# The last 64 channels of two batches share one 128-column transpose, with high and low parts on the two halves of the partitions

**Profile.** How to read it: one execution, slowest core, us unless ns; L and a number is a source line. 1 busy time by engine, 2 the same in 40 slices (tenths; PEclk the granted TensorE clock), 3 DMA queues, 4 the chain that set the end, 5 groups by cost and what they waited for, 6 DMA issues and landing times.

```text
span 3116.8 us, 57002 instructions
## 1 busy us (share of the span) xinstructions
PE 3033.9 (97%) x17590; PEld 2870.7 (92%) x17590; DVE 2452.7 (79%) x4263; ACT 1323.3 (42%) x2474; POOL 1633.2 (52%) x1537
## 2 busy tenths in 40 slices
PE   6888999999999999999999999999999999999999
PEld 4666589989989999999999999999999999999999
DVE  8888677777788887878888787878878787887776
ACT  2223356666676343334333343433334343333443
POOL 7888036666776654544454454545545454552221
PEclk9999999999999999999999999999999999999999
DMA  7776833233334665656666665665666665665442
GB/s 243 275 275 215 296 122 119 102 110 120 112 113 146 233 238 202 237 213 234 224 225 227 213 239 207 239 225 213 233 220 229 214 239 213 222 233 170 130 151 65
DMA packets 213489, 618.46 MB, mean 198 GB/s; under 512 B 20324, under 2 KB 61540, under 8 KB 211236
## 3 DMA queue, kind: packets, MB, share of 16 engines
q1 hardware_dynamic: 202692, 593.85, 54.1%
q10 hardware_dynamic: 10640, 22.71, 2.4%
HBM read 399.82 MB, written 216.66 MB: 198 GB/s over the span
## 4 chain that ended last, share of the span: by engine, by line
PE 82%; POOLq 6%; DVE 4%; issue 3%; ACT 1%; POOL 1%; DMA 1%; DVEq 1%; ACTq 0%; SPq 0%
PE banks L1805 63%; PE banks L1621 10%; POOLq L1179 6%; PE banks L1738 4%; PE banks L1740 2%; PE banks L1697 1%; POOL head L1177 1%; PE banks L1882 1%; PE banks L1719 1%; PE banks L1721 1%; DVE hl L884 1%; DMA m_scr<-mst 1%; DVE angle L898 1%; ACT un L1440 0%; DVE wl L910 0%
## 5 line engine op out<-in xcount | busy, mean ns | idle before, releaser
L1805 PE MATMUL banks<-zh,wh 128*128 128x384 f32 x3828 | 1286.3, 336 | 7.5 <-DVE rbuf L978 3.7
L1805 PE MATMUL banks<-zh,wl 128*128 128x384 f32 x3828 | 1280.2, 334 | 0.0
L1805 PE MATMUL banks<-zl,wh 128*128 128x384 f32 x3828 | 1279.7, 334 | 0.0
L978 DVE TENSOR_TENSOR rbuf<-rbuf,banks 128x384 f32<-128x384 f32 x1161 | 642.3, 553 | 300.4 <-PE banks L1805 264.5
L1805 PEld LDWEIGHTS banks<-zh,wh 128*128 128x128 f32 x3828 | 719.4, 188 | 9.4 <-issue 4.6
L1805 PEld LDWEIGHTS banks<-zl,wh 128*128 128x128 f32 x3828 | 719.4, 188 | 0.0
L1805 PEld LDWEIGHTS banks<-zh,wl 128*128 128x128 f32 x3828 | 718.9, 188 | 0.0
L1212 POOL TENSOR_TENSOR wsum<-wraw 128x384 f32<-128x384 f32 x176 | 178.7, 1016 | 1019.0 <-DVE wl L910 893.0
L1426 ACT ACTIVATE wh<-wsum 128x384 fp32r<-128x384 f32 x704 | 370.9, 527 | 719.6 <-PE banks L1805 701.2
L1426 ACT ACTIVATE wh<-wraw 128x384 fp32r<-128x384 f32 x528 | 278.6, 528 | 501.1 <-PE banks L1805 501.1
L910 DVE TENSOR_TENSOR wl<-wsum,wh 128x384 fp32r<-128x384 f32 x664 | 452.4, 682 | 30.8 <-ACT wh L1426 1.6
(11 more groups left out here) (151 smaller groups left out, 4276.9 us busy)
## 6 DMA issues: line engine op xcount, KB each, us to landing
wraw<-w_pairs SPq DMA_DIRECT2D x176, 768.0 KB, 6.9
rbuf<-y_scr SPq DMA_DIRECT2D x175, 768.0 KB, 5.8
y_scr<-rbuf SPq DMA_DIRECT2D x159, 768.0 KB, 4.0
xin<-x_pad SPq DMA_DIRECT2D x22, 1728.0 KB, 8.3
z_scr<-zsc SPq DMA_DIRECT2D x33, 768.0 KB, 4.2
zraw<-z_scr SPq DMA_DIRECT2D x33, 768.0 KB, 7.6
x_scr<-x1s SPq DMA_DIRECT2D x22, 576.0 KB, 3.0
mbuf<-m_scr SPq DMA_DIRECT2D x33, 384.0 KB, 3.3
```

The lines of the kernel that those rows point to most:

```text
L978: dve.tensor_tensor(part, part, dst(k, i), ALU.add).then_inc(r_done, 1)
L1805: last = pe.matmul(dst, l[w][:, q, :], r[par][:, operand, q, :], start=starts and q == 0 and t == 0, stop=q == 2 and t == 2, skip_group_ch ...
```

**Timings so far.**

| what | before |
|---|---|
| median of 3 runs | 3118.69 us (3117.99 to 3120.23) |
| the profiled execution | 3118.56 us, span 3116.8 us |
| granted TensorE clock, mean | 0.994 |
| TensorE busy, whole span | 3033.9 us (97%) |
| VectorE / ScalarE / GpSimd busy | 79% / 42% / 52% |
| 700 to 830 us (stage C), 130 us | PE 130.00, DVE 100.54, ACT 87.08, POOL 88.26 us busy |
| 2800 to 2950 us (into stage E), 150 us | PE 150.00, DVE 108.69, ACT 59.84, POOL 43.25 us busy |
| transposes of `un`, of `x2s`, of `u3` | 264, 264 and 264, mean 272 ns each |
| all chain time by engine | PE 82% |

**Computes.**

```python
B, S, D = 4, 4224, 192
# stage A: x = convolution over 7 positions, softmax weights per head
# stage B: mixed = real(fft(fft(x, axis=1), axis=2))
u = x + mixed
un = (u - mu) / np.sqrt(var + 1e-06)            # mu, var over the 192 channels
x2 = u + np.maximum(un @ w_ch1, 0.0) @ w_ch2    # w_ch1 192x768, w_ch2 768x192
theta = x2 @ w_theta                            # 192x192
zr, zi = x2 * np.cos(theta), x2 * np.sin(theta)
y = w_tok_r @ zr + w_tok_i @ zi                 # 4224x4224 each, per batch
u3 = x2 + y
out = u3 + np.maximum(u3 @ w_ch, 0.0)           # w_ch 192x192
```

**Change tried.** The rests of two batches (64 channels each) are put side by side in a tile of their own (`un_rest`, `x2_rest`, `u3_rest`), and one 128x128 transpose takes both: the rest of the first batch lands on partitions 0 to 63, that of the second on 64 to 127. For each of the two, ScalarE writes the high part on one half of the partitions of `ur2`, `yr2` or `er`, and VectorE writes the low part on the other half. The rest weights now hold the high part on both halves (`w1hr`, `wthr`, `wchr`) and the low part on both halves (`w1lr`, `wtlr`, `wclr`). The number of products stays. Transposes go from 8 to 6 for each tile in `un` and `x2s`, and from 4 to 3 for each half tile in `u3`. An evacuation of the rest of 128x512 becomes two of 64x256 in stage C; one evacuation of 128x512 in stage E becomes one of 128x256 and two of 64x128.

```diff
@@ -188,13 +188,15 @@
         w1l = alloc(C, "w1l", [P, F], F32R)
-        w1s = alloc(C, "w1s", [P, F], F32R)
+        w1lr = alloc(C, "w1lr", [P, F], F32R)
         mbuf = alloc(C, "mbuf", [P, BD])
-        un = alloc(C, "un", [P, B, D + D2])
+        un = alloc(C, "un", [P, B, D])
+        un_rest = alloc(C, "un_rest", [P, B * D2])
+        w1hr = alloc(C, "w1hr", [P, F], F32R)
         uh1 = alloc(C, "uh1", [P, B * P], F32R)
         ul1 = alloc(C, "ul1", [P, B * P], F32R)
-        uh2 = alloc(C, "uh2", [P, B * P], F32R)
-        ul2 = alloc(C, "ul2", [P, B * P], F32R)
+        ur2 = alloc(C, "ur2", [P, B * P], F32R)
         w2s = alloc(C, "w2s", [P, HB, 2, D], F32R)
...
@@ -202,11 +204,11 @@
         hl = alloc(C, "hl", [P, HB, B * P], F32R)
-        x2s = alloc(C, "x2s", [P, B, D + D2])
+        x2s = alloc(C, "x2s", [P, B, D])
+        x2_rest = alloc(C, "x2_rest", [P, B * D2])
         yh1 = alloc(C, "yh1", [P, B * P], F32R)
         yl1 = alloc(C, "yl1", [P, B * P], F32R)
-        yh2 = alloc(C, "yh2", [P, B * P], F32R)
-        yl2 = alloc(C, "yl2", [P, B * P], F32R)
+        yr2 = alloc(C, "yr2", [P, B * P], F32R)
         theta = alloc(C, "theta", [P, BD])
...
@@ -331,6 +334,23 @@
         up_bank = (2, 3, 4, 5, 2, 3)
+        def rest_in(e):
+            return bank[1][D2 * e:D2 * e + D2, 0:2 * P].rearrange("p (j t) -> p j t", j=2)
+        def rest_out(t, e, low=0):
+            half_of = slice(0, D2) if e == low else slice(D2, P)
+            return t[half_of].rearrange("p (j e t) -> p j e t", j=2, e=2)[:, :, e, :]
+        def er_in(u, e):
+            return banks[D2 * e:D2 * e + D2, u % 2, 2 * P:3 * P]
+        def er_out(u, e, low=0):
+            return er[u % 2][slice(0, D2) if e == low else slice(D2, P), P * e:P * e + P]
...
@@ -884,9 +904,17 @@
+            def low_rest(t):
+                for e in range(2):
+                    last = dve.tensor_tensor(rest_out(t, e, 1), rest_in(e), f32(rest_out(t, e)), ALU.subtract)
+                return last
             def low_y(n, i):
                 dve.wait_ge(yh_ready, 2 * n - 1 + i)
-                dve.tensor_tensor((yl1, yl2)[i][:], bank[i][:], f32((yh1, yh2)[i][:]), ALU.subtract).then_inc(yl_ready, 1)
+                if i:
+                    low_rest(yr2).then_inc(yl_ready, 1)
+                else:
+                    dve.tensor_tensor(yl1[:], bank[0][:], f32(yh1[:]), ALU.subtract).then_inc(yl_ready, 1)
...
@@ -938,7 +966,7 @@
                 dve.tensor_tensor(ul1[:], bank[0][:], f32(uh1[:]), ALU.subtract)
-                dve.tensor_tensor(ul2[:], bank[1][:], f32(uh2[:]), ALU.subtract).then_inc(ul_ready, 1)
+                low_rest(ur2).then_inc(ul_ready, 1)
...
@@ -1086,7 +1114,10 @@
                 dve.wait_ge(eh_ready, number)
-                dve.tensor_tensor(el[u % 2][:], banks[:, u % 2, :], f32(eh[u % 2][:]), ALU.subtract).then_inc(el_ready, 1)
+                dve.tensor_tensor(el[u % 2][:], banks[:, u % 2, 0:2 * P], f32(eh[u % 2][:]), ALU.subtract)
+                for e in range(2):
+                    last = dve.tensor_tensor(er_out(u, e, 1), er_in(u, e), f32(er_out(u, e)), ALU.subtract)
+                last.then_inc(el_ready, 1)
...
@@ -1187,9 +1218,9 @@
-            for n, lo, raw, hi in ((1, w1l[:], w1_raw[:, 0], w1h[:]), (3, w1s[D2:P], w1_raw[D2:P, 1], w1t[D2:P]),
-                                   (4, w2s[:, :, 1], w2_raw[:], w2s[:, :, 0]), (5, wtl[:], wt_raw[:, 0], wth[:]),
-                                   (7, wts[D2:P], wt_raw[D2:P, 1], wtt[D2:P])):
+            for n, lo, raw, hi in ((1, w1l[:], w1_raw[:, 0], w1h[:]), (2, w1lr[:], w1_raw[:, 1], w1hr[:]),
+                                   (3, w2s[:, :, 1], w2_raw[:], w2s[:, :, 0]), (4, wtl[:], wt_raw[:, 0], wth[:]),
+                                   (5, wtlr[:], wt_raw[:, 1], wthr[:])):
                 pool.wait_ge(cwh_ready, n)
...
@@ -1348,13 +1379,11 @@
             high_c(w1h[:], w1_raw[:, 0])
-            high_c(w1s[0:D2], w1_raw[0:D2, 1])
             evac_a(NG - 1, 1)
-            high_c(w1t[D2:P], w1_raw[D2:P, 1])
+            high_c(w1hr[:], w1_raw[:, 1])
             high_c(w2s[:, :, 0], w2_raw[:])
             high_c(wth[:], wt_raw[:, 0])
-            high_c(wts[0:D2], wt_raw[0:D2, 1])
-            high_c(wtt[D2:P], wt_raw[D2:P, 1])
+            high_c(wthr[:], wt_raw[:, 1])
             evac_t(NG - 1, 0, 3)
...
@@ -1391,13 +1420,23 @@
-            def twice_x2(n):
+            def rest_of_x2(n):
                 act.wait_ge(x2_ready, n)
-                act.activation(x2s[:, :, D:D + D2], x2s[:, :, P:D], ACT.Copy).then_inc(x2_twice, 1)
+                wait(act, xt_ready, 2 * n - 2)
+                act.activation(x2_rest[:].rearrange("p (b r) -> p b r", b=B), x2s[:, :, P:D],
+                               ACT.Copy).then_inc(x2r_ready, 1)
+            def high_rest(t):
+                for e in range(2):
+                    last = act.activation(rest_out(t, e), rest_in(e), ACT.Copy)
+                return last
             def high_y(n, i):
                 act.wait_ge(xt_ready, 2 * n - 1 + i)
-                act.activation((yh1, yh2)[i][:], bank[i][:], ACT.Copy).then_inc(yh_ready, 1)
+                if i:
+                    high_rest(yr2).then_inc(yh_ready, 1)
+                else:
+                    act.activation(yh1[:], bank[0][:], ACT.Copy).then_inc(yh_ready, 1)
...
@@ -1441,14 +1480,16 @@
-            def twice_u(n):
+            def rest_of_u(n):
                 act.wait_ge(un_ready, n + 1)
-                act.activation(un[:, :, D:D + D2], un[:, :, P:D], ACT.Copy).then_inc(un_twice, 1)
+                wait(act, ut_ready, n)
+                act.activation(un_rest[:].rearrange("p (b r) -> p b r", b=B), un[:, :, P:D],
+                               ACT.Copy).then_inc(rest_ready, 1)
             def high_u(n):
                 act.wait_ge(ut_ready, n + 1)
                 act.activation(uh1[:], bank[0][:], ACT.Copy)
-                act.activation(uh2[:], bank[1][:], ACT.Copy).then_inc(uh_ready, 1)
+                high_rest(ur2).then_inc(uh_ready, 1)
...
@@ -1560,14 +1601,18 @@
                 wait(act, ep_ready, number - 2)
-                act.activation(eh[u % 2][:], banks[:, u % 2, :], ACT.Copy).then_inc(eh_ready, 1)
+                act.activation(eh[u % 2][:], banks[:, u % 2, 0:2 * P], ACT.Copy)
+                for e in range(2):
+                    last = act.activation(er_out(u, e), er_in(u, e), ACT.Copy)
+                last.then_inc(eh_ready, 1)
             def high_pair(p, u):
                 high_e(4 * p + (u + 1), u)
-            def twice_u3(t, h, number):
+            def rest_of_u3(k, h, number):
                 act.wait_ge(r_done, number + 2)
-                act.activation(t[:, 2 * h:2 * h + 2, D:D + D2], t[:, 2 * h:2 * h + 2, P:D], ACT.Copy).then_inc(u3_twice, 1)
+                act.activation(u3_rest[k][:, P * h:P * h + P].rearrange("p (b r) -> p b r", b=2),
+                               u3[k][:, 2 * h:2 * h + 2, P:D], ACT.Copy).then_inc(u3r_ready, 1)
...
@@ -1582,14 +1627,13 @@
                         act.wait_ge(ec_in, 48)
-                        for hi, lo in ((wch[:], wc_raw[:, 0]), (wcs[0:D2], wc_raw[0:D2, 1]),
-                                       (wct[D2:P], wc_raw[D2:P, 1])):
-                            act.activation(hi, lo, ACT.Copy).then_inc(ech_ready, 1)
+                        for hi, raw in ((wch[:], wc_raw[:, 0]), (wchr[:], wc_raw[:, 1])):
+                            act.activation(hi, raw, ACT.Copy).then_inc(ech_ready, 1)
                     if not first and i < 4:
                         high_pair(p - 1, i)
                     if i > 2:
                         j, h = QUARTERS[i - 3]
-                        twice_u3(u3[2 * (i4 % 2) + j], h, mixed(LAST, p, i))
+                        rest_of_u3(2 * (i4 % 2) + j, h, mixed(LAST, p, i))
...
@@ -1692,9 +1736,14 @@
-            def transposed(src, part):
+            def transposed(src):
                 for b in range(B):
-                    last = pe.transpose(bank[part][:, P * b:P * b + P], src[:, b, P * part:P * part + P], idn[:])
+                    last = pe.transpose(bank[0][:, P * b:P * b + P], src[:, b, 0:P], idn[:])
+                return last
+            def rest_transposed(src):
+                for j in range(2):
+                    last = pe.transpose(bank[1][:, P * j:P * j + P], src[:, P * j:P * j + P], idn[:])
                 return last
...
@@ -1730,7 +1779,7 @@
                 accumulate(bank[up_bank[k]][:], ((w1h[:, col], uh1[:]), (w1h[:, col], ul1[:]), (w1l[:, col], uh1[:]),
-                                                (w1s[:, col], uh2[:]), (w1s[:, col], ul2[:]))).then_inc(hp_ready, 1)
+                                                (w1hr[:, col], ur2[:]), (w1lr[:, col], ur2[:]))).then_inc(hp_ready, 1)
...
@@ -1742,8 +1791,8 @@
             def transpose_x2(n, i):
-                pe.wait_ge(x2_twice if i else x2_ready, n)
-                transposed(x2s, i).then_inc(xt_ready, 1)
```

(72 more changed lines are left out.)

**Estimate beforehand.** TensorE was taken to bound the kernel wherever the change acts: 198 transposes at 0.11 us save 21.8 us (14.5 in stage C, 7.3 in stage E), so 3118.7 - 21.8 + 1 = 3098 us, range 3094 to 3104 us.

**Effect.** About level: a run takes 0.21% less time than it did.

| what | before | after |
|---|---|---|
| median of 12 runs each | 3119.2 us | 3112.41 us (3109.85 to 3117.0) |
| ratio to before | | 0.9979, 95% interval 0.9972 to 0.9986 |
| the profiled execution | 3118.56 us, span 3116.8 us | 3111.19 us, span 3109.4 us |
| granted TensorE clock, mean | 0.994 | 0.993 |
| chain of the page: TensorE / VectorE | 82% / 4% | 73% / 10% |

What follows compares the result with a forecast made beforehand.

Steps and rivals of the forecast that it cites:

- 1 us at the end: Very end of the kernel: last half tiles go through transpose, split and product one after another; 1 us allowed as loss.
- the price of a transpose: TensorE's chain: a block of four transposes takes 0.44 us, so each one removed saves 0.11 us.
- 7.3 us: Stage E: 264 transposes become 198, and the 66 that go save 7.3 us.
- the slack of stage C: Stage C: last `hl` done at 707.76 us, used by TensorE at 708.89 us, leaving 1.13 us of slack.
- The term of the splits: Stage C: two instructions of 256 elements for one of 512, +0.2 us on ScalarE and VectorE per split rest.
- 14.5 us forecast for it: Stage C: 132 transposes fewer over 33 tiles, two each from `un` and `x2s` per tile, save 14.5 us.
- The forecast of the other side: Stage E: 64-partition instructions cost nearly 689 ns, VectorE bounds it, stage C loses its slack; near 3126 us; slower 0.03.

**Why the prediction was right in stage E and wrong in stage C.**

The change takes 198 transposes from TensorE (132 in the MLP stage C, 66 in the output stage E) and makes the splits into high and low parts longer on ScalarE and VectorE. I forecast that the time would fall by all of their 21.8 us, less 1 us at the end, to 3098 us. It fell by 6.8 us, to 3112.4 us. (A plain step of stage C is one in which no operands for the next stage are split; a z group is three steps near the stage's end in which they are.)

**The main cause.** In stage C the time of a step passed from TensorE to a loop through VectorE's and ScalarE's program order: reduce the angle (VectorE), sines, normalize, first relu (ScalarE), the low part `hl` of the hidden layer, the splits `yr` and `ur` of the transposed rests, the angle again (VectorE). One turn of it takes 17.55 us in the changed kernel, and the plain steps measured 17.56 us, although TensorE by itself needs only 17.34 us, against 17.80 us before. With the angle reduced ahead of the split of u, the same instructions in another order, the changed kernel took 3098.8 us: 13.6 us less. The same move in the kernel before gave no measurable gain (ratio 0.9994, 0.9985 to 1.0003). The longer splits are what closed the loop: with the same transposes dropped from stage C alone, the kernel took 3112.4 us with the old splits and 3120.3 us with the new ones.

**Right: the price of a transpose, and stage E.** I took 0.11 us each from the chain. Four less per step moved the plain step of stage C from 17.80 to 17.34 us wherever the loop was short enough (0.115 us each) and the step of stage E from 17.18 to 16.77 us (0.10 us each). With the change in stage E alone the kernel took 3113.9 us, 6.2 us less than the kernel before beside it, where I had forecast 7.3 us less 1 us at the end. The longer splits of stage E cost the step nothing. The tail after the last full step grew by 0.2 us, where I had allowed 1 us.

**Wrong: the slack of stage C.** I had read 1.13 us between the end of the last `hl` and its use by TensorE, "of which the change takes 0.44 us by fewer transposes and about 0.2 us by longer splits", and so put the loss in stage C at nothing. The term of the splits was mis-sized, twice over. The step holds two such splits, `yr` and `ur`, and I counted one. And each takes not 0.2 but 0.37 us: VectorE went from 0.60 us for one 128x512 instruction to 0.88 us for two of 64x256, and the instruction ahead of them from 0.53 to 0.62 us (0.61 to 0.69 us for the other pair). That makes 0.74 us, and 0.44 + 0.74 = 1.18 us is more than 1.13. The slack too was smaller than it looked at that one wait. Said of the loop: 17.55 - 0.74 = 16.8 us a turn before (an estimate), 1.0 us below TensorE's 17.80, and 17.55 us after, 0.21 us above TensorE's 17.34. I had added up lengths of single instructions; that neighbours no longer overlap shows only from start to start. With each split made in one 128x256 instruction (the placing of the parts left out) the kernel took 3098.3 us, so this term decided. With the change in stage C alone the kernel took 3120.3 us, no faster than before.

**Also wrong: the slack was taken as the same in all steps.** I read it in one plain step near 700 us. In the last nine or so steps the two engines also split operands for the next stage, and the chain of the kernel before, from 850 to 905 us, already ran round the loop with no TensorE line in it. Four transposes less per step were worth next to nothing there (54.7 us for three steps with the transposes dropped and the old splits kept, 54.9 us before), and the longer splits came at full price: 57.2 us, 2.3 us more for three steps. It is what 3 x 0.74 = 2.2 us would give. The whole stage, from the first `mlp_down` to the last, went from 575.4 to 574.2 us: 5.3 us less in 22 plain steps, 1.7 us less in the 13th step, 5.8 us more in the z groups. Of the 14.5 us forecast for it, 10.3 came with the transposes dropped and the old splits kept; so about 4 us was never to be had there, and about 9 us went to the longer splits (by single profiled executions, in which the 13th step alone differs by 1.9 us).

**The forecast of the other side** had VectorE bound stage E, with splits of 64 partitions as dear as the whole. It failed: 64x128 took 288 ns, not 689. (The step that I called about 16 us measures 17.18 us.) The harm was in stage C, which I had mentioned only as a consequence.

**The lost overlap.** In the changed kernel a split is two instructions on 64 partitions: the first reads the lower half and writes the upper, the second the reverse. The first began 0.62 us after the instruction ahead of it, and the pair took 0.89 us. With each instruction writing the half that it reads, it was 0.53 and 0.87 us; with two instructions over all 128 partitions, 0.53 and 0.65 us. This fits a rule that the Trainium skill states, as a model, in "VectorE: DVE Perf Modes", section "Two Vector instructions with no wait between them": a Vector instruction whose input or output starts in another group of 32 partitions than the last one in the same memory starts only when all earlier ones have finished. By that rule the three forms are held at three, two and no starts, and the trace agrees: the hold before the pair is there in the first form alone, and those within the pair and behind it in the first two. The page gives no price for a hold; here it is about 0.1 us (0.62 - 0.53 before the pair, 0.89 - 0.65 for the two others).

What stays open: the profiled execution also began stage C 2.4 us earlier and lost 2.1 us between the last `mlp_down` and stage E. Both differences are of the size by which they vary between kernels that share that code (the first `mlp_down` at 418.9 to 423.8 us over the kernels run, that stretch 1843.1 to 1846.5 us), and I draw nothing from them. Why the first step with z parts stays at 18.2 us or more when the parts are dealt out three and three, and what sets the 13th step, was not settled.

**What to carry to other kernels.**

A slack of about a microsecond at one wait is not a reserve of the stage: follow the chain backwards from the engine that is about to take over, through its own program order and that of its partner, until the loop closes, and price the change on that loop, once for each time that it is passed. Read the chain in every kind of step, for where the busy engine already is not on it, taking its work away gains nothing. And when a change makes the loop longer, look for an instruction in it that nobody waits for yet: moving one split behind the angle gave twice what the change itself had given.

**What the runs showed of the hardware.**

VectorE instructions that move between halves of the partitions cost start-to-start time that their own duration hides: 64x256 lasts 422 ns and 128x256 lasts 409 ns on average, but a pair takes 0.88 against 0.65 us. ScalarE shows the like, though each of its instructions writes the half that it reads: the pair of 64x256 of `ur` took 0.79 us to the next instruction (two of 0.38 us, end to end), the pair of 128x256 took 0.53 us.

GpSimd's tiny steps (128x4, 0.20 us) took 0.97, 0.91 and 0.89 us while VectorE reduced the angle. The timeline of GpSimd in the changed kernel, where VectorE's three long instructions of that reduction run from 702.51 to 705.55 us:

```profile
702.20 0.20 POOL L1271 TENSOR_TENSOR newton<-newton,ve 128x4 f32<-128x4 f32 x1
702.55 0.97 POOL L1273 TENSOR_SCALAR newton<-newton 128x4 f32<-128x4 f32 x1 [0.16 <-issue]
703.67 0.91 POOL L1275 TENSOR_TENSOR rstd<-rstd,newton 128x4 f32<-128x4 f32 x1
704.72 0.89 POOL L1269 TENSOR_TENSOR newton<-rstd 128x4 f32<-128x4 f32 x1
...
706.40 0.19 POOL L1273 TENSOR_SCALAR newton<-newton 128x4 f32<-128x4 f32 x1 [0.16 <-issue]
```

In the kernel before the same steps grow from 0.20 to 0.97 us at 709.29 us, just after VectorE begins the reduction at 709.25 us. That the one slows the other is read from this coincidence; no run took it apart. It was not on the chain here, but the normalizing of a tile cannot start before these steps are done, and they were done only at 707.29 us.
